# Expert 0's first blocks wait for fewer scatters, and the last scatters alternate with weight splits

## The edit

Three semaphores (`x_sent_early` for turns 0 and 1, `x_sent_mid` for turn 2, `x_sent_late` for turn 3) take the place of one. VectorE works out after turns 1 and 2 whether expert 0 has enough rows for its blocks 0, 1 and 2 (`first_needs`), and ScalarE loads each of these blocks once the scatters that fill it have landed. Block 0 is loaded, turned and multiplied without the list of blocks; its `down` comes ahead of the second block's `up`, with the second block's rows turned in the middle. `list_y_rows` moves behind the splits of blocks 1 and 2. The last 14 scatters go in pairs, with the split of one chunk of the second expert's weights behind each pair, in an order of chunks that overwrites only tiles already sent. Tables of the list move to other places.

```diff
+EARLY_TURNS = 2
+EARLY_SENT = 2 * TURN_FROM[EARLY_TURNS]
+MID_SENT = 2 * TURNS[EARLY_TURNS]
+EARLY_BLOCKS = 3
...
-        q_flat = q_sb[:, :, :, :].rearrange("p a b t -> p (a b t)")
         table = LISTED * EXPERTS
-        at_end, at_start, rowval = (q_flat[0:1, n * table:(n + 1) * table].rearrange("p (b e) -> p b e", e=EXPERTS)
+        probsT_flat = probsT[:, :, :, :].rearrange("p a h t -> p (a h t)")
+        at_end, at_start, rowval = (probsT_flat[0:1, n * table:(n + 1) * table].rearrange("p (b e) -> p b e", e=EXPERTS)
                                     for n in range(3))
-        cnt = q_flat[:, 3 * table:3 * table + EXPERTS * TILES].rearrange("p (e j) -> p e j", e=EXPERTS)
+        probs_1 = probs[:, 1, :, :].rearrange("p h k -> p (h k)")
+        cnt = probs_1[:, 0:EXPERTS * TILES].rearrange("p (e j) -> p e j", e=EXPERTS)
         to_y, is_pick = (probs[:, 0, :, :].rearrange("p h k -> p (h k)")[:, n * 2 * TILES * EXPERTS:(n + 1) * 2 * TILES * EXPERTS]
                          .rearrange("p (t k e) -> p t k e", k=2, e=EXPERTS) for n in range(2))
-        tri_n = q_flat[:, 4 * table:4 * table + EXPERTS * EXPERTS].rearrange("p (e j) -> p e j", e=EXPERTS)
+        tri_n = probs_1[:, EXPERTS * TILES:EXPERTS * (TILES + EXPERTS)].rearrange("p (e j) -> p e j", e=EXPERTS)
...
+        def second_chunk(n):
+
+            return (n + TILES - CHUNKS) % CHUNKS
...
-                sp.dma_start(w_raw[:, n % RING, :], wall[n // CHUNKS, :, (n % CHUNKS) * CHUNK:
-                             (n % CHUNKS + 1) * CHUNK]).then_inc(w_in[n % RING], 16)
+                c = n if n < CHUNKS else second_chunk(n - CHUNKS)
+                sp.dma_start(w_raw[:, n % RING, :], wall[n // CHUNKS, :, c * CHUNK:(c + 1) * CHUNK]
+                             ).then_inc(w_in[n % RING], 16)
...
-            for n in range(12, CHUNKS):
+            for n in range(12, CHUNKS + RING):
                 load_w(n)
 
-            with sp.Fori(1, STAGES) as s:
+            sp.wait_ge(x_sent_early, 16 * EARLY_SENT)
+            sp.sem_inc(early_landed, 1)
+            for n in range(CHUNKS + RING, CHUNKS + RING + 2):
+                load_w(n)
+            sp.wait_ge(x_sent_mid, 16 * MID_SENT)
+            sp.sem_inc(mid_landed, 1)
+            for n in range(CHUNKS + RING + 2, CHUNKS + RING + 4):
+                load_w(n)
+            sp.wait_ge(x_sent_late, 16 * (2 * TILES - EARLY_SENT - MID_SENT))
+            sp.sem_inc(early_landed, 1)
+            sp.sem_inc(mid_landed, 1)
+            for n in range(CHUNKS + RING + 4, 2 * CHUNKS):
+                load_w(n)
+            with sp.Fori(2, STAGES) as s:
...
-                        in_=x_rows[:, tile, :], in_offset=None).then_inc(x_sent, 16)
+                        in_=x_rows[:, tile, :], in_offset=None).then_inc(
+                            x_sent_early if turn < EARLY_TURNS else
+                            x_sent_mid if turn == EARLY_TURNS else x_sent_late, 16)
...
+            def split_next(s, n, c, place):
+
+                a = n % RING
+                pool.wait_ge(w_in[a], s * (16 * CHUNKS // RING) + 16 * (n // RING + 1))
+                pool.sem_inc(chunk_seen, 1)
+                hi = w_split[:, place + c * CHUNK:place + (c + 1) * CHUNK]
+                lo = w_split[:, STAGE + place + c * CHUNK:STAGE + place + (c + 1) * CHUNK]
+                pool.tensor_scalar(hi, w_raw[:, a, :], 1.0, 0.0, ALU.mult, ALU.add).then_inc(split_hi, 1)
+                pool.wait_ge(split_hi, s * CHUNKS + n + 1)
+                pool.tensor_tensor(lo, w_raw[:, a, :], hi.bitcast(F32), ALU.subtract).then_inc(split, 1)
...
                     if n < CHUNKS:
                         split_chunk(n)
                         n += 1
-
-
-            def split_next(s, c, place):
-
-                a = c % RING
-                pool.wait_ge(w_in[a], s * (16 * CHUNKS // RING) + 16 * (c // RING + 1))
-                pool.sem_inc(chunk_seen, 1)
-                hi = w_split[:, place + c * CHUNK:place + (c + 1) * CHUNK]
-                lo = w_split[:, STAGE + place + c * CHUNK:STAGE + place + (c + 1) * CHUNK]
-                pool.tensor_scalar(hi, w_raw[:, a, :], 1.0, 0.0, ALU.mult, ALU.add).then_inc(split_hi, 1)
-                pool.wait_ge(split_hi, s * CHUNKS + c + 1)
-                pool.tensor_tensor(lo, w_raw[:, a, :], hi.bitcast(F32), ALU.subtract).then_inc(split, 1)
+                    elif turn >= EARLY_TURNS:
+                        if n == CHUNKS:
+                            pool.wait_ge(x_sent_early, 16 * EARLY_SENT)
+                        split_next(1, n - CHUNKS, second_chunk(n - CHUNKS), 2 * STAGE)
+                        n += 1
...
-            pool.wait_ge(x_sent, 16 * 2 * TILES)
-            for c in range(CHUNKS):
-                split_next(1, c, 2 * STAGE)
+            pool.wait_ge(x_sent_mid, 16 * MID_SENT)
+            pool.wait_ge(x_sent_late, 16 * (2 * TILES - EARLY_SENT - MID_SENT))
+            for c in range(n - CHUNKS, CHUNKS):
+                split_next(1, c, second_chunk(c), 2 * STAGE)
...
+                    if first and k == KF // 2:
+                        turn_rows(b + 1)
...
-            pe.wait_ge(lists_ready, 1)
             turn_rows(0)
             up(0, 0)
-            turn_rows(1)
             turn_h(0)
+            down(0, 0, True)
+            pe.wait_ge(lists_ready, 1)
             up(1, expert_of(1))
             turn_rows(2)
-            down(0, 0, True)
             turn_h(1)
             with pe.Fori(2, BLOCKS) as b:
...
-            act.wait_ge(x_sent, 16 * 2 * TILES)
-            act.dma_start(xs[:, :], x_sorted[0:P, :]).then_inc(xs_in, 16)
+            def load_early(b, landed):
+                row = act.value_load(block_row[0:1, bass.ds(b, 1)], min_val=0, max_val=DUMMY) if b else 0
+                needed = act.value_load(first_needs[0:1, b:b + 1], min_val=1, max_val=2)
+                act.wait_ge(landed, needed)
+                act.dma_start(xs[:, :], x_sorted[bass.ds(row, P), :]).then_inc(xs_in, 16)
+
+            act.wait_ge(first_known, 2)
+            load_early(0, early_landed)
+            copy_rows(0)
+            relu(0)
+            copy_h(0)
             act.wait_ge(lists_ready, 1)
-            copy_rows(0)
-            load_rows(1)
-            relu(0)
+            load_early(1, early_landed)
             copy_rows(1)
-            load_rows(2)
-            copy_h(0)
-            with act.Fori(1, BLOCKS) as b:
+            act.wait_ge(first_known, 3)
+            load_early(2, mid_landed)
+            relu(1)
+            copy_rows(2)
+            act.wait_ge(early_landed, 2)
+            load_rows(3)
+            store_rows(0)
+            copy_h(1)
+            with act.Fori(2, BLOCKS) as b:
...
+            def need_rows(b):
+
+                dve.tensor_scalar(first_needs[:, b:b + 1], row_of[0:1, 0:1], float((b + 1) * P), 1.0, ALU.is_lt,
+                                  ALU.add).then_inc(first_known, 1)
...
+                    if PLACE_AT.index(step) == EARLY_TURNS - 1:
+                        need_rows(0)
+                        need_rows(1)
...
             place(len(TURNS) - 2)
+            need_rows(2)
...
+            split_rows(0)
             n_e, nb, end, start, val, last_row, first_moved, moved = (e8[:, j, :] for j in range(8))
...
-            split_rows(0)
+            split_h(0)
+            split_rows(1)
+            copy_y(0, True)
+            split_rows(2)
+            split_h(1)
             list_y_rows()
-            split_rows(1)
-            split_h(0)
-            split_rows(2)
-            copy_y(0, True)
-            split_h(1)
             with dve.Fori(2, BLOCKS) as b:
```

More of the change, by code:

```diff
@@ L97, in build @@
         block_end = sb("block_end", [1, EXPERTS], I32)
-        sb("to_64_bytes", [1, EXPERTS])
+        first_needs = sb("first_needs", [1, EARLY_BLOCKS], I32)
         sb("to_2048_bytes", [P, 120])
@@ L240, in build @@
         y_listed = sem("y_listed")
-        x_sent = sem("x_sent")
+        x_sent_early = sem("x_sent_early")
+        x_sent_late = sem("x_sent_late")
+        x_sent_mid = sem("x_sent_mid")
+        early_landed = sem("early_landed")
+        mid_landed = sem("mid_landed")
+        first_known = sem("first_known")
         x_zeroed = sem("x_zeroed")
@@ L481, in _ @@
                     for c in range(CHUNKS):
-                        split_next(j * 2 + odd, c, odd * 2 * STAGE)
+                        split_next(j * 2 + odd, c, c, odd * 2 * STAGE)
             await_last_use(EXPERTS)
             for c in range(CHUNKS):
-                split_next(EXPERTS, c, 0)
+                split_next(EXPERTS, c, c, 0)
             def gather(t):
@@ L503, in _ @@
             for c in range(CHUNKS):
-                split_next(EXPERTS + 1, c, 2 * STAGE)
+                split_next(EXPERTS + 1, c, c, 2 * STAGE)
                 if c + 1 in MIX_AT:
@@ L1044, in _, with split_rows, split_h, copy_y @@
             then = link
+            def split_rows(b):
+                dve.wait_ge(xs_hi_made, b + 1)
```

(26 more changed lines are left out.)

## The program it belongs to

```python
k_p = k.reshape(B, H, Sp, pool, D).mean(axis=3)     # 576 keys -> 72; v the same way
scores = scale * np.matmul(q, k_p.transpose(0, 1, 3, 2))
attn = softmax(scores)
x = np.matmul(attn, v_p)                            # -> 2304 tokens x 512
logits = x @ w_gate
noisy_logits = logits + np.log1p(np.exp(x @ w_noise)) * noise
top2 = np.argpartition(-noisy_logits, 2, axis=1)[:, :2]
for e in range(8):
    for k in range(2):
        mask = top2[:, k] == e
        h = np.maximum(x[mask] @ w1[e], 0.0)        # 512 -> 1024
        out[mask] += top2_w[mask, k, None] * (h @ w2[e])
h = out @ w_in                                      # 512 -> 2048
result = np.maximum(0.01 * h, h) @ w_out
```

## Where the time went without the edit

| What | us |
|---|---|
| median of three runs | 1104.15 |
| the profiled execution's own time / its span | 1103.91 / 1102.2 |
| TensorE busy | 1033.5 (94% of the span) |
| attention's last matmul on TensorE ends | 113.26 |
| VectorE makes the list of blocks | 123.80 to 131.38 |
| last scatter issued / first block's rows asked for | 133.30 / 136.04 |
| first `up` matmuls' results on ScalarE (block 0, two halves) | 146.08 and 148.80 |
| second block's `up` begins | 152.49 |
| GpSimd splits the second expert's first chunk from | 136.18 |

### Profiler output for the unedited kernel

The page is one execution under the profiler, slowest core; times in us unless marked ns, Lnnn a source line. Parts: engine busy times, 40 slices in busy tenths (PEclk is TensorE's granted clock), DMA queues, the critical chain, the costliest instruction groups (busy, mean ns, idle before and its releaser), DMA issues.

```text
span 1102.2 us, 16369 instructions
## 1 busy us (share of the span) xinstructions
PE 1033.5 (94%) x5180; PEld 870.6 (79%) x5181; DVE 378.9 (34%) x678; ACT 272.5 (25%) x497; POOL 379.6 (34%) x413
## 2 busy tenths in 40 slices
PE   5988289999999999999999995899999999999998
PEld 4887268888888888888888884788888888888887
DVE  5988542122212221222122212653333333333222
ACT  3443012222222222222222220232222222222222
POOL 3338691280917355371908202950100100000000
PEclk9988589999999999999999997899999999999999
DMA  8945452151524333251514212421101101001000
GB/s 296 337 145 189 178 160 77 57 180 39 171 67 140 97 111 127 80 158 49 173 63 144 95 38 72 147 78 39 39 20 58 39 20 58 20 1 39 1 1 38
DMA packets 53779, 105.75 MB, mean 96 GB/s; under 512 B 7408, under 2 KB 7536, under 8 KB 53744
## 3 DMA queue, kind: packets, MB, share of 16 engines
q1 hardware_dynamic: 35312, 63.33, 18.1%
q10 hardware_dynamic: 12672, 23.07, 6.3%
q0 software_dynamic: 5760, 18.88, 5.1%
HBM read 77.47 MB, written 27.79 MB: 95 GB/s over the span
## 4 chain that ended last, share of the span: by engine, by line
PE 79%; issue 9%; DVE 7%; POOL 3%; DMA 1%; ACT 1%; SPq 0%; POOLq 0%; DVEq 0%; ACTq 0%
PE ps L603 23%; PE ps L605 23%; PE ps L604 23%; PE ps L629 3%; POOL w_split L467 2%; PE ps L561 2%; PE ps L610 1%; PE ps L539 1%; POOL w_split L465 1%; PE ps L671 1%; DVE maxima L906 1%; PE ps L549 1%; DVE x L1149 1%; DVE k_sum L892 1%; DMA k_raw<-in_kT_dram 1%
## 5 line engine op out<-in xcount | busy, mean ns | idle before, releaser
L467 POOL TENSOR_TENSOR w_split<-w_raw,w_split 128x512 fp32r<-128x512 f32 x144 | 186.3, 1294 | 12.0
L465 POOL TENSOR_SCALAR w_split<-w_raw 128x512 fp32r<-128x512 f32 x144 | 92.3, 641 | 226.7 <-PE ps L605 224.7
L603 PE MATMUL ps<-w_split,xs_hi 128*128 (+1 forms) x344 | 138.4, 402 | 3.9 <-DVE xs_lo L1108 3.9
L603 PE MATMUL ps<-w_split,hT_hi 128*128 (+1 forms) x344 | 139.0, 404 | 2.0 <-DVE hT_lo L1115 2.0
L605 PE MATMUL ps<-w_split,hT_lo 128*128 (+1 forms) x344 | 135.4, 394 | 0.0
L605 PE MATMUL ps<-w_split,xs_lo 128*128 (+1 forms) x344 | 134.7, 391 | 0.0
L604 PE MATMUL ps<-w_split,hT_hi 128*128 (+1 forms) x344 | 134.6, 391 | 0.0
L604 PE MATMUL ps<-w_split,xs_hi 128*128 (+1 forms) x344 | 134.6, 391 | 0.0
L492 POOL DMA_INDIRECT y_in<-y_blocks,y_rows x36 | 34.8, 968 | 269.1 <-DVE x L1149 194.8
L603 PE MATMUL ps<-x_hi,w_split 128*128 128x512 f32 (+1 forms) x320 | 120.5, 377 | 1.4 <-DVE x_lo L1157 1.4
L604 PE MATMUL ps<-x_lo,w_split 128*128 128x512 f32 (+1 forms) x320 | 118.8, 371 | 0.0
(11 more groups left out here) (147 smaller groups left out, 1505.3 us busy)
## 6 DMA issues: line engine op xcount, KB each, us to landing
w_raw<-in_wall_dram SPq DMA_DIRECT2D x160, 256.0 KB
xs<-x_sorted ACTq DMA_DIRECT2D x45, 256.0 KB, 2.7
y_blocks<-y_sb ACTq DMA_DIRECT2D x43, 256.0 KB, 2.0
k_raw<-in_kT_dram SPq DMA_DIRECT2D x16, 288.0 KB, 5.5
q_sb<-in_qT_dram SPq DMA_DIRECT2D x18, 256.0 KB, 5.2
v_raw<-in_vT_dram SPq DMA_DIRECT2D x16, 288.0 KB, 5.2
out_dram<-h_sb SPq DMA_DIRECT2D x10, 256.0 KB, 2.0
x_sorted<-zero_rows SPq DMA_DIRECT2D x9, 256.0 KB, 4.1
```

The source lines that it names most:

```text
L465: pool.tensor_scalar(hi, w_raw[:, a, :], 1.0, 0.0, ALU.mult, ALU.add).then_inc(split_hi, 1)
L467: pool.tensor_tensor(lo, w_raw[:, a, :], hi.bitcast(F32), ALU.subtract).then_inc(split, 1)
L603: pe.matmul(out_ap, lhs_hi, rhs_hi, start=first, stop=False)
```

## Timing with the edit

The kernel now needs 0.6% less time.

The changed kernel takes 1098.44 us (median of six runs, 1095.64 to 1099.14), against 1104.2 us before (six runs, 1102.9 to 1107.57). The ratio is 0.994, with a 95% interval of 0.9922 to 0.9958: 5.8 us faster, where 14 us were forecast, and outside the range of 1086.5 to 1094.5 us. The profiled execution took 1099.14 us, with a span of 1097.4 us.

The account below looks back on a forecast made before the run. The prediction took block 2's `up` (13.5 to 16 us sooner) and the last scatters ahead of block 3's `up` as two bounds, both giving about 14 us; it forecast 1090.0 us, range 1086.5 to 1094.5.

Parts of the forecast that it names:

- the idle 16.04 us ahead of the first rows: ScalarE's wait from 119.94 to 136.04 us for the last scatters; the change was to take it away.
- stretch: GpSimd's weight splits would lengthen VectorE's 7.6 us list of blocks, between block 0's row split and second split; no size given.
- the start of block 2's `up`: First bound, on TensorE: start at 149 to 151.5 us against 165.00, a gain of 13.5 to 16 us.
- Block 0's rows asked for: ScalarE's request for block 0's rows, near 120.2 us instead of 136.04, 15.8 us sooner.
- Their load: Block 0's rows land 2.8 us after they are asked for.
- From there to block 0's `down`: Stretch from the landing of block 0's rows to its `down` on TensorE, forecast to start at 135 to 138 us.
- `down` of block 0: On TensorE, from its start at 135 to 138 us until block 1's `up` at 142 to 144 us.
- `up` of block 1: On TensorE, from its start at 142 to 144 us until block 2's `up` at 149 to 151.5 us.
- block 0's latencies: Block 0's `down` runs ahead of block 1's `up` with its own latencies uncovered; no separate size given.
- The second bound: Last scatters end near 146 us, land by 148 to 150; after the 10.1 us list, block 3's `up` starts at 161 to 164.
- strongest way to no gain: Alternating scatters and splits slow each other, landing at 165 us or later; blocks 2 and 3 wait; about 1105 us.
- The forecast of 14 us: Gain over the kernel before that both bounds, block 2's `up` and the last scatters, were said to give.

## Review

### Why the prediction was wrong in size and right in direction

**The main cause of the gain is that block 0 no longer waits for all scatters.** The prediction had that: the idle 16.04 us ahead of the first rows go away. With the changed kernel's alternation taken away, the wait for all scatters put back and the list of blocks made during it, the kernel took 1107.62 us; with the early wait and no alternation 1094.29 us. That is 13.3 us for the early wait. The new order of the blocks gives nothing of its own: with it alone the kernel is 0.27% slower than before (1107.62 against 1104.49 us). So of one set of runs side by side, the early wait gives 13.3 us, the order costs 3.1 us and the splits between the scatters cost 4.4 us (1098.67 against 1094.29), which leaves 5.8 us.

**The largest measured part of the shortfall is the other half of the change, the splits between the scatters.** The prediction said that they would "stretch" the list of blocks, gave no size for it, and counted them neither in the ranking ahead of block 0's rows nor in the rows' load. Without them the same early kernel takes 1094.29 and 1093.58 us in two sets of runs, with them 1098.44 and 1098.67 us: 4.4 us where both ran side by side, a third of the 13.3 us. They brought nothing: with the change the second expert's last split ends at about 170.8 us, and its first block (block 5, two blocks of 12.27 us behind block 3's start at 172.19) begins near 197 us; without the alternation that split ends at 169.6 us, still some 20 us early. Put into the kernel before, alone, they made it 12 us slower (1116.46 us), because each split delays the scatters behind it on the same engine.

**How they cost it.** While a split runs on GpSimd, some of VectorE's small operations are held until it ends: a cast of 45 numbers took 1.23 us instead of 0.18 and ended at 142.64 us, beside a split that ended at 142.61 us. The Trainium skill, "SBUF — State Buffer", section "Who interferes with whom", says that VectorE and GpSimd share a pair of ports, and "Issue order, not op shape, decides who blocks"; the trace agrees for this cast, which started 0.06 us behind the split, but not for the operation on 1x360 elements of 135.60 us, which started 0.28 us ahead of its neighbour of 135.88 us and was held all the same (1.30 us instead of 0.52). This hit the two serial pieces of VectorE's work that the change had just put on the path. The last picks and weights up to ScalarE's last exponential took 7.7 us from the end of attention instead of 6.6. The list of blocks took 11.7 us instead of 7.6, and VectorE's split of block 0's hidden rows waited for it until 142.88 us, 2.2 us behind ScalarE's half of that work (140.70 us).

**What is not settled there.** Counted from the end of attention, block 3 starts at 63.97 and 63.74 us before, 55.36 and 55.46 us with the change, and 53.16 and 53.27 us without the alternation. So the traces show only 2.1 to 2.2 us of the alternation's 4.4 us: some 1.3 us until block 0's rows are asked for (8.3 to 8.4 us against 7.1), and some 0.7 us in their load (3.64 us against 2.9), beside weight loads that the kernel without the alternation does not make until 139 us. The 4 us of the longer list do not appear, because without the alternation ScalarE's second activation of block 0 begins 2.5 us or more after its input, in both traces, for a reason that the profile does not name. The rest, some 2 us, lies in an earlier end of attention, 114.1 and 114.5 us against 116.5 and 116.8. The first split by which the two kernels differ starts only at 122.24 us, behind that end, so it cannot have moved it; why the ends differ is not shown.

**The step that failed in the sum: the start of block 2's `up`.** The prediction put it at 149 to 151.5 us and it came at 158.94 us. The terms, forecast and measured (`up` multiplies by w1, `down` by w2):

- Block 0's rows asked for: 120.2 us forecast, 125.14 us measured, 4.9 us late. Of this 3.5 us is attention's end, 116.83 us against the 113.30 us of the only trace there was; the unchanged kernel profiled again ended attention at 117.20 us, so the forecast took one trace's end for a fixed point. Another 1.1 us is the ranking beside the splits, and most of the rest is ScalarE reading the flag of block 0 into a register.
- Their load: 2.8 us forecast, 3.64 us measured, beside scatters and weight loads.
- From there to block 0's `down`: 12 to 15 us forecast, 14.8 us measured (128.78 to 143.62), the upper end. In it block 0's `up` took 8.2 us (131.42 us to ScalarE's reading of its second half at 139.62), against 7.3 us before the change (141.55 to 148.80); the granted clock was 0.50, the lower of the two levels, until about 136 us. From there to `down` it took 4.0 us, 2.2 us of it for VectorE's list.
- `down` of block 0: 6 to 7 us forecast, 7.6 us measured (143.62 to 151.18). TensorE had idled 2.70 us ahead of it, and the granted clock fell to 0.50 from 144 to 146 us: the first seven matmuls took 3.4 us, and seven take 1.6 us at 0.23 us each.
- `up` of block 1: 7 to 7.5 us forecast, 7.8 us measured (151.18 to 158.94).

Every term came near or above its upper end. Counted from the end of attention, block 2 was forecast 35.7 to 38.2 us later and came 42.1 us later, 3.9 us past the upper end; without the alternation it came 39.9 and 40.2 us later, some 2 us past it. The prediction knew that block 0's latencies were now uncovered, but priced them as waits alone, with no sum for the operations that the splits hold and none for the clock that TensorE loses by waiting.

**The second bound held in kind.** The prediction had the last scatters issued near 146 us and landed by 148 to 150 us, and the list for the way back behind them as the limit of block 3. The last scatter was issued at 148.53 us, as turn 2 began 3.2 us later than in the trace before (120.00 against 116.80 us); a pair with a split took 4.4 to 4.8 us against the 4.45 us counted on, so scatters and splits hardly slowed each other, which was the prediction's strongest way to no gain. The list did run just ahead of block 3's `up`, but it cost 0.73 us of idle time, because block 2 was late itself and hid nearly all of its 10.5 us.

**Why the medians show 5.8 us and the traces 8.4.** From the end of attention to block 3 the change is worth 8.3 to 8.6 us. Outside of that stretch every run moves: attention ends anywhere from 113.30 to 117.20 us in eight traces, and from block 3 to the end it is 923.1 to 925.2 us. In the means of two traces each, 1.4 us of the gain is lost in a later end of attention and 1.2 us in a longer stretch behind block 3, together the 2.6 us between the two numbers. Two traces for each kernel are too few to say whether either holds on average, so this difference stays open. The forecast of 14 us was too large by either number.

### What to carry to other kernels

When a wait is taken away, price the serial chain that takes its place at the speed it will have beside its new neighbours: small operations of VectorE next to GpSimd's arithmetic (here 11.7 us instead of 7.6 for one list), and TensorE at the clock that it has after idling. Work that is ready in time already is not worth moving forward, least of all onto an engine whose queue feeds the critical path. Before a term of a few microseconds is read from one trace, ask whether the same point stands still in a second one.

### What the runs showed of the hardware

A VectorE operation of 0.18 us was held for 1.23 us, and one of 0.52 us for 1.50 us, beside GpSimd's tensor operations of 1.26 to 1.45 us; beside scatters alone the same list took 7.6 to 7.8 us, before the change and with the alternation taken out of it. In the changed kernel TensorE worked until 140.93 us and then idled for 2.70 us; the granted clock was 1.00 from 138 to 142 us, 0.86 from 142 to 144, 0.50 from 144 to 146 and 1.00 again from 148 us on, with TensorE busy from 143.62 us. The handover from the experts to the dense stage has more than one length in the same kernel: from the last `down` to the first turned tile it is 17.81 us in one trace of the kernel before (669.95 to 687.76) and 16.20 us in the other (673.61 to 689.81). With the change it is 17.83 and 17.84 us, without the alternation 16.24 and 17.83 us, with the new order alone 16.63 us and with the alternation alone 16.20 us.
